# Small last tiles of layer 2 with their high and low parts side by side, and other numbers of warming products

## The chip, the core and the metric

The kernel runs on one core of one Trainium2 chip. The metric is the device time of one execution in microseconds (us), of which the median over several executions is given.

## The reference

Linear attention, then two mixture-of-experts layers over N = 2304 tokens of D = 512 features, with E = 8 experts of F = 1024 hidden features.

```python
kv = einsum('bhsd,bhse->bhde', k, v); out = einsum('bhsd,bhde->bhse', q, kv)
x = out / sqrt(mean(out*out) + 1e-6) * g_norm          # per head, then laid out as (N, D)

# layer 1: tokens with x @ w_skip > 0 alone
e = argmax(x @ w_gate); gate = softmax(x @ w_gate)[e]
x = x + gate * (relu(x @ w1[e]) @ w2[e])

# layer 2: the first 576 tokens of each expert, others give zero
e = argmax(x @ w_gate2); gate = softmax(x @ w_gate2)[e]
out = gate * (relu(x @ w1b[e]) @ w2b[e])
```

## The kernel before

**Layers and places.** Each layer sorts its experts by the number of their tokens and works them off in places 0 to 7. A place has a fixed size: in layer 2 these are 352, 384, 352, 328, 312, 304, 288 and 272 token rows (`L2.sizes`), cut into tiles of 128 rows, three to a place (`L.tiles[e][t]`). The third tiles have 96, 128, 96, 72, 56, 48, 32 and 16 rows. Tokens beyond a place's size would go to an overflow part.

**Precision by splitting.** Products run in fp32r. Each operand a is split into a high part, its fp32r rounding, and a low part, the difference. A product is then three: high x high, high x low and low x high, summed in PSUM. So there are `w1h`, `w1l`, `w2h`, `w2l`, the turned features `xth`, `xtl` and the hidden values `hth`, `htl` (two halves of the tile `ht`, the low half behind the high one).

**One place of layer 2.** GpSimd gathers the tokens' rows from `x_dram` (L466). TensorE transposes them (`features`, L1120); ScalarE and VectorE make the high and low part of what it wrote. `up` makes eight blocks f of 128 hidden features: twelve products each (L1143 to L1145) into one of three PSUM banks, TensorE going on to block f once the low part of block f-3 is made. For each block ScalarE makes the high part of a chunk of w2 (L609), then the hidden values' high part (L606, `hi_part`), and VectorE the low part of the chunk (L909) and of the hidden values (L904, `low_part`). `down` makes the results of a tile: for each of 8 blocks three products of 512 streamed columns (L1189 to L1191), with the hidden values as stationary, into one of two banks `Y`. ScalarE scales the result by the gate weight into `yrow` (L672, `result`), GpSimd scatters it to the output (L476).

**Order.** Each engine has its order written out, and semaphores join them. TensorE: `up` of place e, transposes for place e+1 (first half), tile 0, transposes (second half), tiles 1 and 2. ScalarE: `up`, then features and w1 of e+1 with the scaling of tile 0 in between, then the scaling of tiles 1 and 2; only then, since w2h and the hidden values are in use until then, the w2 chunks of place e+1. GpSimd: scatters of place e, then the gather of place e+2.

**Between the layers.** Layer 1's last rows go to `x_dram`, the logits come back from it, VectorE routes (`route`), and `place` on TensorE counts tokens, runs 12 warming products (`keep_warm`, a product of constants whose result nobody reads, two passes each, L1013), and makes the table of rows by place (L1107, 18 passes) from the one-hot rows `hot` (L809), which VectorE makes in three parts. Then it runs 22 warming products while the rows are gathered. Ahead of `place(L2)` stand 24 warming products. Layer 1 uses the same `place`.

## Time and profile before

| what | value |
|---|---|
| median of 3 runs | 579.35 us (578.01 to 580.75) |
| profiled execution | 579.63 us |
| its span, first to last instruction | 577.9 us |
| mean granted TensorE clock | 0.97 of full |
| TensorE matmuls busy | 544.4 us, 94% of the span |
| VectorE, ScalarE, GpSimd busy | 320.3, 276.2, 163.9 us |

Busy time of TensorE is that of products which overlap each other at their ends. PE is TensorE, PEld its loads of the stationary operand, DVE VectorE, ACT ScalarE, POOL GpSimd. A granted clock of 1.00 is 2.4 GHz, of 0.50 it is 1.2 GHz. An idle time says what ended it.

### The profile page before, as it was taken

How to read it: one execution, taken by the hardware profiler on the slowest of the kernel's cores; microseconds unless marked ns; L12 is line 12 of the kernel's file. 1: busy time of each engine (PE TensorE's matmuls, PEld its weight loads, DVE VectorE, ACT ScalarE, POOL GpSimd, SP SyncE). 2: the span in 40 equal slices, each digit the busy share in tenths (PEclk: the TensorE clock that was granted, in tenths of full speed). 3: DMA queues.
4: the chain of work that ended last, by engine and by line, in shares of the span. 5: the costliest groups of instructions: out<-in, count | busy, mean ns of one | idle time of the engine just before them, and what ended most of it. 6: DMA issues, size and time to landing. Idle time of an engine off the chain costs nothing.

```text
span 577.9 us, 10238 instructions
## 1 busy us (share of the span) xinstructions
PE 544.4 (94%) x4000; PEld 486.4 (84%) x4001; DVE 320.3 (55%) x661; ACT 276.2 (48%) x597; POOL 163.9 (28%) x163
## 2 busy tenths in 40 slices
PE   7689999999999999997689999999999999999993
PEld 7678779899999999997679889898987979797881
DVE  0114999868868877886345635355353627355410
ACT  1018962667757766863004635255353536354420
POOL 6002662353363264324130020130402113130101
PEclk9798998999999999999888999999999999999998
DMA  8995332797567576720129752735645361420000
GB/s 278 396 410 198 154 130 77 241 398 283 209 231 252 201 277 218 252 81 21 25 59 338 293 201 64 251 121 167 221 146 186 121 251 50 168 55 19 14 19 13
DMA packets 46805, 102.43 MB, mean 177 GB/s; under 512 B 11531, under 2 KB 11531, under 8 KB 46752
## 3 DMA queue, kind: packets, MB, share of 16 engines
q1 hardware_dynamic: 39328, 86.23, 41.6%
q0 software_dynamic: 5536, 15.41, 8.3%
q8 instruction: 35, 0.57, 0.4%
q10 hardware_dynamic: 1888, 0.07, 0.2%
q14 instruction: 18, 0.15, 0.1%
HBM read 89.70 MB, written 13.51 MB: 179 GB/s over the span
## 4 chain that ended last, share of the span: by engine, by line
PE 82%; DVE 8%; DMA 4%; issue 2%; ACT 1%; SPq 1%; POOL 0%; POOLq 0%; DVEq 0%
PE bank L1189 8%; PE bank L1157 8%; PE bank L1191 8%; PE bank L1190 8%; PE bank L1139 8%; PE bank L1144 7%; PE bank L1143 7%; PE bank L1145 7%; PE bank L1120 4%; PE bank L1159 3%; PE bank L1141 3%; PE bank L1174 3%; PE bank L1024 3%; DMA vin<-in_v 3%; PE bank L1067 2%
## 5 line engine op out<-in xcount | busy, mean ns | idle before, releaser
L909 DVE TENSOR_TENSOR w2l<-w2raw,w2h 128x512 fp32r<-128x512 f32 x128 | 88.4, 690 | 64.4 <-ACT w2h L609 61.8
L476 POOL DMA_INDIRECT out_rows<-yrow,rows_of x24 | 25.5, 1063 | 212.5 <-ACT yrow L672 198.4
L1143 PE MATMUL bank<-xt,w1h 128*128 128x352 f32 (+6 forms) x256 | 79.5, 311 | 0.0
L1144 PE MATMUL bank<-xt,w1h 128*128 128x352 f32 (+6 forms) x256 | 79.5, 311 | 0.0
L1145 PE MATMUL bank<-xt,w1l 128*128 128x352 f32 (+6 forms) x256 | 79.3, 310 | 0.0
L609 ACT CAST w2h<-w2raw 128x512 fp32r<-128x512 f32 x128 | 78.4, 613 | 0.0
L1189 PE MATMUL bank<-w2h,ht 128*128 128x512 f32 (+6 forms) x192 | 77.1, 401 | 0.0
L1190 PE MATMUL bank<-w2l,ht 128*128 128x512 f32 (+6 forms) x192 | 75.7, 394 | 0.0
L1191 PE MATMUL bank<-w2h,ht 128*128 128x512 f32 (+6 forms) x192 | 75.6, 394 | 0.0
L1157 PE MATMUL bank<-ht,w2h 128*128 128x384 f32 (+5 forms) x256 | 69.3, 353 | 0.6 <-DVE yt L930 0.6
L1139 PE MATMUL bank<-xt,w1h 128*128 128x384 f32 (+5 forms) x256 | 68.6, 351 | 0.3 <-DVE xt L961 0.3
L588 ACT CAST w1h<-w1raw 128x1024 fp32r<-128x1024 f32 x64 | 64.8, 1053 | 0.0
L442 POOL TENSOR_TENSOR w1l<-w1raw,w1h 128x1024 fp32r<-128x1024 f32 x16 | 39.0, 2453 | 83.5 <-ACT w1h L588 83.5
L895 DVE TENSOR_TENSOR w1l<-w1raw,w1h 128x1024 fp32r<-128x1024 f32 x48 | 58.1, 1240 | 7.4 <-ACT w1h L588 7.4
L1141 PE MATMUL bank<-xt,w1l 128*128 128x192 f32 (+5 forms) x256 | 61.6, 241 | 0.0
L1159 PE MATMUL bank<-ht,w2l 128*128 128x192 f32 (+5 forms) x256 | 61.5, 240 | 0.0
L672 ACT ACTIVATE yrow<-bank,gslot 128x512 f32<-128x512 f32 (+6 forms) x24 | 16.5, 687 | 94.2 <-PE bank L1191 94.2
L466 POOL DMA_INDIRECT rows<-x_dram,rows_of x40 | 46.9, 1172 | 42.2 <-DVE rows_of L827 30.6
L606 ACT ACTIVATE ht<-bank 128x352 fp32r<-128x352 f32 (+6 forms) x64 | 28.3, 442 | 52.8 <-PE bank L1145 52.8
L904 DVE SCALAR_TENSOR_TENSOR ht<-bank,ht 128x352 fp32r<-128x352 f32 (+6 forms) x64 | 31.7, 495 | 36.7 <-ACT ht L606 36.5
L1013 PE MATMUL bank<-ones,ident 128*128 128x128 f32 x304 | 44.9, 317 | 5.6 <-POOL ident L398 3.2
L1159 PEld LDWEIGHTS bank<-ht,w2l 128*128 128x128 f32 x256 | 48.9, 191 | 0.0
(140 smaller groups left out, 987.3 us busy)
## 6 DMA issues: line engine op xcount, KB each, us to landing
w1raw<-in_moe_w SPq DMA_DIRECT2D x16, 2048.0 KB, 9.4
w2raw<-in_moe_w SPq DMA_DIRECT2D x16, 2048.0 KB, 9.3
x_dram<-xa SPq DMA_DIRECT2D x6, 792.0 KB, 3.3
qin<-in_q SPq DMA_DIRECT2D x4, 1152.0 KB, 14.6
kin<-in_k SPq DMA_DIRECT2D x3, 1152.0 KB, 17.7
vin<-in_v SPq DMA_DIRECT2D x3, 1152.0 KB, 18.6
kin<-in_k SPq DMA_DIRECT2D x2, 576.0 KB, 5.6
vin<-in_v SPq DMA_DIRECT2D x2, 576.0 KB, 6.8
```

The costliest lines, as they stand in the source:

```text
L609: A.copy(w2h[:, f, :], w2raw[g % 2][:, f, :]).then_inc(w2_hi, 1)
L909: V.tensor_tensor(w2l[:, f, :], w2raw[g % 2][:, f, :], w2h[:, f, :].bitcast(F32), ALU.subtract)\
L1139: T.matmul(HID[f % 3][:, 0:2 * n].rearrange("p (s n) -> p s n", s=2), w1h[:, c, cols], xt[:, :, c, 0:n], start=(c == 0), stop=False)
L1141: last = T.matmul(ps, w1l[:, c, cols], xth[:, c, 0:n], start=False, stop=(c == KC - 1))
L1143: T.matmul(ps, w1h[:, c, cols], xth[:, c, 0:n], start=(c == 0), stop=False)
L1144: T.matmul(ps, w1h[:, c, cols], xtl[:, c, 0:n], start=False, stop=False)
L1145: last = T.matmul(ps, w1l[:, c, cols], xth[:, c, 0:n], start=False, stop=(c == KC - 1))
L1157: T.matmul(Y[d % 2][:, 0:2 * n].rearrange("p (s n) -> p s n", s=2), w2h[:, f, cols], ht[:, :, f, 0:n], start=(f == 0), stop=False)
L1159: last = T.matmul(Y[d % 2][:, 0:n], w2l[:, f, cols], hth[:, f, 0:n], start=False, stop=(f == FC - 1))
L1189: T.matmul(Y[r % 2][0:n, :], hth[:, f, s:s + n], w2h[:, f, :], start=(f == 0), stop=False)
L1190: T.matmul(Y[r % 2][0:n, :], hth[:, f, s:s + n], w2l[:, f, :], start=False, stop=False)
L1191: last = T.matmul(Y[r % 2][0:n, :], htl[:, f, s:s + n], w2h[:, f, :], start=False, stop=(f == FC - 1))
```

## The change

For the places of layer 2 whose third tile has at most 64 rows (`LOW`: places 4 to 7), the hidden values are laid out so that the third tile's high part (64 columns, `HALF`) and its low part (64 columns) lie side by side. One product with this stationary of 128 columns and w2h then gives high x high in PSUM partitions 0 to 63 and low x high in partitions 64 to 127. High x low stays a product of its own, with 64 stationary columns. ScalarE copies partitions 64 to 127 into the new tile `lows`, VectorE adds partitions 0 to 63, and the scaling reads the sum. In places 4 to 6 this scaling is issued within `up` of the next place, behind `hi_part(1)`; in place 7 at the end. VectorE's low part of the hidden values is made in two pieces in these places. The warming products ahead of `place(L2)` become 35 instead of 24, those within it 10 instead of 12.

```diff
--- before.py
+++ after.py
@@ -101,8 +101,13 @@
     w2raw = [at(f"w2raw{u}", (5 + 2 * u) * W, [P, FC, D]) for u in range(2)]
     xt = at("xt", R0, [P, 2, KC, NMAX], F32R)
     xth, xtl = xt[:, 0], xt[:, 1]
-    ht = at("ht", R0 + 2 * KC * NMAX * 4, [P, 2, FC, NMAX], F32R)
+
+
+    hx = at("hx", R0 + 2 * KC * NMAX * 4, [P, FC, 2 * NMAX], F32R)
+    ht = hx[:].rearrange("p f (s n) -> p s f n", s=2)
     hth, htl = ht[:, 0], ht[:, 1]
+    FULL = (L2.nt - 1) * P
+    assert 2 * FULL + P <= 2 * NMAX
     assert (2 * KC + 2 * FC) * NMAX * 4 <= R1 - R0
     L1.rows = [at(f"rows1_{u}", R1 + u * L1.nt * XW * 4, [P, L1.nt, XW]) for u in range(3)]
     L2.rows = [at(f"rows2_{u}", R1 + u * ROWS, [P, L2.nt, XW]) for u in range(2)]
@@ -113,6 +118,9 @@
 
     yt = at("yt", SM, [P, KC, L1.n])
     ypart = [at(f"ypart{u}", SM + (KC + u) * L1.n * 4, [P, L1.n]) for u in range(2)]
+
+    lows = at("lows", HS, [HALF, D])
+    assert D <= 4 * L1.n
     turn = at("turn", SM + (KC + 2) * L1.n * 4, [P, KC, P + E])
     assert (KC + 2) * L1.n * 4 + KC * (P + E) * 4 <= PS - SM
 
@@ -246,6 +254,7 @@
         hid_part, hid_sum = sem("hid_part"), sem("hid_sum")
         yt_done, yt_part, yt_sb = sem("yt_done"), sem("yt_part"), sem("yt_sb")
         back_done = sem("back_done")
+        low_sb, low_sum = sem("low_sb"), sem("low_sum")
         y_done, y_sb, y_out = sem("y_done"), sem("y_sb"), two("y_out")
         lgb_sb, lgd_in = sem("lgb_sb"), sem("lgd_in")
         ov_yback, ov_ytd, ov_ytsb, ov_yl = sem("ov_yback"), sem("ov_ytd"), sem("ov_ytsb"), sem("ov_yl")
@@ -292,6 +301,25 @@
             if g >= 1:
                 eng.wait_ge(w1_lo_pool, KC // 2 * min(g, E))
             eng.wait_ge(w1_lo, KC * (g + 1) - KC // 2 * min(g, E))
+
+        def stacked(L, e, t):
+
+            return L is L2 and L.tiles[e][t][1] <= HALF
+
+        LOW = [e for e in range(E) if stacked(L2, e, L2.nt - 1)]
+
+        def hidden_high(L, e, f, s, n):
+            return hx[:, f, s:s + n] if L is L2 and e in LOW else hth[:, f, s:s + n]
+
+        def hidden_low(L, e, f, s, n):
+            if L is L2 and e in LOW:
+                return hx[:, f, FULL + HALF:FULL + HALF + n] if s == FULL else hx[:, f, FULL + P + s:FULL + P + s + n]
+            return htl[:, f, s:s + n]
+
+        def low_pieces(L, e):
+
+            n = L.sizes[e]
+            return [(0, FULL), (FULL, n - FULL)] if L is L2 and e in LOW else [(0, n)]
 
         def turned_ps(L, e, i):
 
@@ -603,7 +631,7 @@
                 def hi_part(f):
                     act.wait_ge(hid_sum if L is L1 else hid_done, FC * g + f + 1)
                     hidden = hs[f % 2] if L is L1 else HID[f % 3]
-                    A.activation(hth[:, f, 0:n], hidden[:, 0:n], ACT.Relu).then_inc(hid_hi, 1)
+                    A.activation(hidden_high(L, e, f, 0, n), hidden[:, 0:n], ACT.Relu).then_inc(hid_hi, 1)
 
                 for f in range(FC):
                     A.copy(w2h[:, f, :], w2raw[g % 2][:, f, :]).then_inc(w2_hi, 1)
@@ -614,6 +642,8 @@
                             hi_part(f - 1)
                     else:
                         hi_part(f)
+                        if f == 1 and e - 1 in LOW:
+                            result(e - 1, L.nt - 1)
                 if L is L1:
                     hi_part(FC - 1)
 
@@ -639,6 +669,25 @@
             def exps(n):
                 act.wait_ge(shifted, n)
                 A.activation(ex[:], sh[:], ACT.Exp).then_inc(exped, 1)
+
+            def lows_beside(e, t):
+                i = e * L2.nt + t
+                act.wait_ge(y_done, i + 1)
+                A.copy(lows[:], Y[(L2.results + i) % 2][HALF:P, :]).then_inc(low_sb, 1)
+
+            def result(e, t):
+                i = e * L2.nt + t
+                r = L2.results + i
+                act.wait_ge(y_done, i + 1)
+                act.wait_ge(y_out[r % 2], 16 * (r // 2))
+                if t == 0:
+                    act.wait_ge(gslot_sb, L2.nt * (e + 1))
+                n = L2.tiles[e][t][1]
+                come = Y[r % 2]
+                if stacked(L2, e, t):
+                    act.wait_ge(low_sum, LOW.index(e) + 1)
+                    come = lows
+                A.activation(yrow[r % 2][0:n, 0:D], come[0:n, :], ACT.Copy, scale=gslot[0:n, i:i + 1]).then_inc(y_sb, 1)
 
             exps(1)
             split_w1(0, range(KC))
@@ -661,25 +710,18 @@
             for e in range(E):
                 up(L2, e)
 
-                def result(t):
-                    i = e * L2.nt + t
-                    r = L2.results + i
-                    act.wait_ge(y_done, i + 1)
-                    act.wait_ge(y_out[r % 2], 16 * (r // 2))
-                    if t == 0:
-                        act.wait_ge(gslot_sb, L2.nt * (e + 1))
-                    n = L2.tiles[e][t][1]
-                    A.activation(yrow[r % 2][0:n, 0:D], Y[r % 2][0:n, :], ACT.Copy,
-                                 scale=gslot[0:n, i:i + 1]).then_inc(y_sb, 1)
-
                 for half in range(2):
                     if e + 1 < E:
                         features(L2, e + 1, half)
                         split_w1(L2.first + e + 1, range(half * KC // 2, (half + 1) * KC // 2))
                     if half == 0:
-                        result(0)
+                        result(e, 0)
                 for t in range(1, L2.nt):
-                    result(t)
+                    if stacked(L2, e, t):
+                        lows_beside(e, t)
+                    else:
+                        result(e, t)
+            result(E - 1, L2.nt - 1)
 
         @block.vector
         def _(dve):
@@ -901,8 +943,10 @@
                 def low_part(f):
                     hidden = hs[f % 2] if L is L1 else HID[f % 3]
                     dve.wait_ge(hid_hi, FC * g + f + 1)
-                    V.scalar_tensor_tensor(htl[:, f, 0:n], hidden[:, 0:n], 0.0,
-                                           hth[:, f, 0:n].bitcast(F32), ALU.max, ALU.subtract).then_inc(hid_lo, 1)
+                    for s, m in low_pieces(L, e):
+                        last = V.scalar_tensor_tensor(hidden_low(L, e, f, s, m), hidden[:, s:s + m], 0.0,
+                                                      hidden_high(L, e, f, s, m).bitcast(F32), ALU.max, ALU.subtract)
+                    last.then_inc(hid_lo, 1)
 
                 for f in range(FC):
                     dve.wait_ge(w2_hi, FC * g + f + 1)
@@ -1000,6 +1044,11 @@
                     for half in range(2):
                         features(L2, e + 1, half)
                         split_w1(L2.first + e + 1, range(half * KC // 2, (half + 1) * KC // 2))
+                if e in LOW:
+                    dve.wait_ge(low_sb, LOW.index(e) + 1)
+                    n = L2.tiles[e][L2.nt - 1][1]
+                    V.tensor_tensor(lows[0:n, :], Y[(L2.results + e * L2.nt + L2.nt - 1) % 2][0:n, :], lows[0:n, :],
+                                    ALU.add).then_inc(low_sum, 1)
             for w in range(2):
                 dve.wait_ge(y_out[w], 16 * (LAST // 2))
             overflow.run(L2, overflow_math)
@@ -1098,7 +1147,7 @@
                     .then_inc(offs_done, 1)
                 T.matmul(cnt_ps, ones[:], here(0), start=True, stop=False)
                 T.matmul(cnt_ps, ones[:], here(1), start=False, stop=True).then_inc(cnt_done, 1)
-                keep_warm(Y[0], 12)
+                keep_warm(Y[0], 12 if L is L1 else 10)
                 T.matmul(tab_ps[:, 0:E * L.nt], ones[:], beyond[:, 0:E * L.nt], start=True, stop=False)
                 pe.wait_ge(spread_sb, n)
                 for t in range(NT):
@@ -1182,13 +1231,24 @@
                     pe.wait_ge(y_sb, L.results + i - 1)
                 r = L.results + i
                 s, n = L.tiles[e][t]
+                if stacked(L, e, t):
+                    T.matmul(Y[r % 2][:, :], hx[:, 0, s:s + P], w2h[:, 0, :], start=True, stop=False)
+                    for f in range(FC):
+                        T.matmul(Y[r % 2][0:HALF, :], hidden_high(L, e, f, s, HALF), w2l[:, f, :],
+                                 start=False, stop=False)
+                        if f >= 1:
+                            last = T.matmul(Y[r % 2][:, :], hx[:, f, s:s + P], w2h[:, f, :],
+                                            start=False, stop=(f == FC - 1))
+                    last.then_inc(y_done, 1)
+                    return
                 for f in range(FC):
                     if t == 0:
                         pe.wait_ge(hid_lo, FC * g + f + 1)
                         pe.wait_ge(w2_lo, FC * g + f + 1)
-                    T.matmul(Y[r % 2][0:n, :], hth[:, f, s:s + n], w2h[:, f, :], start=(f == 0), stop=False)
-                    T.matmul(Y[r % 2][0:n, :], hth[:, f, s:s + n], w2l[:, f, :], start=False, stop=False)
-                    last = T.matmul(Y[r % 2][0:n, :], htl[:, f, s:s + n], w2h[:, f, :], start=False, stop=(f == FC - 1))
+                    high, low = hidden_high(L, e, f, s, n), hidden_low(L, e, f, s, n)
+                    T.matmul(Y[r % 2][0:n, :], high, w2h[:, f, :], start=(f == 0), stop=False)
+                    T.matmul(Y[r % 2][0:n, :], high, w2l[:, f, :], start=False, stop=False)
+                    last = T.matmul(Y[r % 2][0:n, :], low, w2h[:, f, :], start=False, stop=(f == FC - 1))
                 last.then_inc(y_done, 1)
 
             overflow = Overflow(pe, "pe")
@@ -1253,7 +1313,7 @@
             turned_back(E - 1, E - 1)
             overflow.run(L1, overflow_products)
 
-            keep_warm(TR[0], 24)
+            keep_warm(TR[0], 35)
             place(L2)
             for half in range(2):
                 features(L2, 0, half)
```

## Rows read from the trace of the kernel before

**Rows 1.** The page, part 4: the chain that ended last, by engine.

```profile
PE 82%; DVE 8%; DMA 4%; issue 2%; ACT 1%; SPq 1%; POOL 0%; POOLq 0%; DVEq 0%
```

**Rows 2.** The chain in order of time, hand-over: start us, us, what.

```profile
287.86 5.32 PE bank L1013 x24
...
293.43 2.23 PE bank L1107 x18
```

**Rows 3.** Timeline, layer 2's results: start us, us, engine, line, operation, stationary, streamed.

```profile
475.11 0.40 PE L1191 MATMUL bank<-w2h,ht 128*56 128x512 f32 x1
475.11 0.19 PEld L1143 LDWEIGHTS bank<-xt,w1h 128*128 128x128 f32 x1
475.35 0.30 PE L1143 MATMUL bank<-xt,w1h 128*128 128x304 f32 x1
...
562.52 0.39 PE L1191 MATMUL bank<-w2h,ht 128*128 128x512 f32 x1
...
562.74 0.40 PE L1189 MATMUL bank<-w2h,ht 128*16 128x512 f32 x1
...
568.06 0.39 PE L1191 MATMUL bank<-w2h,ht 128*16 128x512 f32 x1
```

**Rows 4.** Timeline, last scaling: start us, us; in brackets idle us, releaser.

```profile
568.49 0.68 ACT L672 ACTIVATE yrow<-bank,gslot 16x512 f32<-16x512 f32 x1 [4.86 <-PE bank L1191]
```

**Rows 5.** Groups of instructions by form: busy us, mean ns, idle before.

```profile
L736 DVE TENSOR_TENSOR xa<-bank,rstd 128x512 f32<-128x512 f32 x18 | 12.4, 691 | 0.6
...
L553 ACT COPY qt<-bank 128x512 f32<-128x512 f32 x18 | 10.6, 587 | 1.9 <-PE bank L1052 1.9
...
L904 DVE SCALAR_TENSOR_TENSOR ht<-bank,ht 128x384 fp32r<-128x384 f32 x8 | 4.5, 558 | 7.1 <-ACT ht L606 7.1
...
L904 DVE SCALAR_TENSOR_TENSOR ht<-bank,ht 128x272 fp32r<-128x272 f32 x8 | 3.5, 442 | 2.3 <-ACT ht L606 2.2
```

**Rows 6.** Timeline, place 7, two hidden blocks on ScalarE.

```profile
545.73 0.40 ACT L606 ACTIVATE ht<-bank 128x272 fp32r<-128x272 f32 x1 [0.61 <-PE bank L1145]
...
547.25 0.40 ACT L606 ACTIVATE ht<-bank 128x272 fp32r<-128x272 f32 x1 [0.61 <-PE bank L1145]
```

**Rows 7.** Timeline from place 4's last result to the transposes for place 6.

```profile
475.55 0.69 ACT L672 ACTIVATE yrow<-bank,gslot 56x512 f32<-56x512 f32 x1 [4.87 <-PE bank L1191]
...
478.90 0.43 ACT L606 ACTIVATE ht<-bank 128x304 fp32r<-128x304 f32 x1 [0.75 <-PE bank L1145]
...
481.76 1.28 POOL L466 DMA_INDIRECT rows<-x_dram,rows_of  x1 [0.30 <-issue]
...
488.79 0.81 PE L1120 MATMUL bank<-ident,rows 128*128 128x128 f32 x4
```

**Rows 8.** Landings by tile rows: the gather issued at 481.76; 440 to 530 us.

```profile
DMA to landing us min/median/max: 3.0/3.0/3.0
...
DMA to landing us min/median/max: 2.7/3.6/4.3
```

**Rows 9.** Stretches: us, busy (instructions) by engine, granted clock, DMA share, GB/s.

```profile
272.90:275.20 2.30, 0.00 (x0) 0.00 (x0) 1.28 (x5) 0.00 (x0) 0.32 (x1) 1.00 0.00 0
276.90:280.20 3.30, 3.30 (x18) 3.30 (x17) 0.00 (x0) 0.00 (x0) 0.17 (x1) 0.51 0.08 27
...
282.60:286.40 3.80, 0.00 (x0) 0.00 (x0) 2.44 (x8) 0.32 (x1) 0.00 (x0) 1.00 0.14 8
287.00:293.70 6.70, 6.70 (x34) 6.70 (x33) 5.84 (x16) 0.00 (x0) 0.00 (x0) 0.50 0.17 4
...
304.10:307.40 3.30, 3.30 (x17) 3.16 (x16) 1.82 (x4) 2.02 (x5) 0.82 (x1) 0.50 0.73 216
```

**Rows 10.** Timeline, hand-over, the one-hot rows of layer 2's table.

```profile
289.67 2.69 DVE L809 TENSOR_TENSOR hot<-lo,lane 128x768 fp32r<-128x768 f32 x3
```

**Rows 11.** The chain in order of time, the same place of layer 1.

```profile
90.62 2.78 PE bank L1013 x24
...
95.18 0.95 PE bank L1107 x6
```

## The prediction

> **What bounds the kernel now.** I read the page's chain first, the work that ended last: 82% of it is TensorE [rows 1]. So the end is set by how many products TensorE streams, except in the hand-over between the layers. There I read the chain in order of time. TensorE counts the tokens, then comes a row of 24 passes, the 12 warming products, with 5.32 us, then the 18 passes of the table with 2.23 us [rows 2]; only behind the table can rows be gathered for layer 2. The reader is to see that warming products, which compute nothing, stand on the chain here, because they lie ahead of the table on TensorE's queue. Last I read layer 2 on the timeline: the last expert's third tile has 16 rows, yet its products follow each other as slowly as those of a full tile [rows 3].
>
> The profiled execution took 579.63 us with a span of 577.9, so 1.7 us lie around the span; the median of the runs is 579.35. I sum against 579.63 and take the 0.3 off at the end.
>
> **Step 1, the small tiles.** Of the sizes 352, 384, 352, 328, 312, 304, 288, 272 the third tile has at most 64 rows in places 4 to 7 (56, 48, 32, 16). Each costs 24 products of 512 columns: in place 7 from 562.74 to 568.06, 23 steps of 0.231 us [rows 3]. The step from the last product of 128 stationary columns to the first of 16 is 0.22, that from 56 columns back to 128 is 0.24 [rows 3]. So the streamed columns set the time, and the width of the stationary, or a change of it, costs nothing that shows. A stationary of 128 columns loads in 0.19, less than a step [rows 3]. The change streams 16 products for 24: 4 tiles x 8 x 0.231 = 7.4 us gained, all on the path.
> No row shows 64 and 128 columns taking turns product by product. I take 0 for it, as the boundaries are the nearest rows. The upper bound is a full stop at each of the 14 switches a tile (56 in all): the tail of a product, 0.40 - 0.23 = 0.17, and a load no longer hidden, 0.19, together 0.36. A gain from it is excluded: both shapes stream 512 columns.
> The Trainium skill, TensorEngine Tiling (Array Packing), Key Properties, says that changing the tiling mode drains TensorE. If 64 columns were a mode of their own, this change would pay that full stop at every switch; the steps at the boundaries show no drain.
>
> **Step 2, the last result.** After the last product ScalarE scaled the 16 rows in 0.68 [rows 4]. Now ScalarE first copies the low half out of PSUM (0.587 for 128x512), VectorE adds it (0.691 for a 128x512 operation that reads PSUM) [rows 5], then comes the scaling. Fewer rows don't shorten such work, as the 0.68 for 16 rows shows. With two hand-overs of some 0.03: +1.3 us, once, on the path; bounds 1.2 and 1.5.
>
> **Step 3, places 4 to 6.** Here ScalarE's copy takes the place of its scaling, VectorE's sum runs while ScalarE prepares the next expert's first weight chunk, and the scaling moves behind hidden block 1 of the next expert. VectorE's low part of 272 columns (0.442) becomes two: 256 columns at 0.425 and 16 to 56 columns at 0.18 to 0.22, by the slope between 272 and 384 columns, 1.04 ns a column [rows 5]. With the weights' low part, of the size of the 0.69 operation, that is 1.30 to 1.34 us a block, against 1.52 in which TensorE makes one at 272 columns [rows 6]. ScalarE idles 0.61 of each such block [rows 6], so the inserted scaling (0.69) is made up in little over one, and TensorE needs a low part only three blocks later. I take 0, hidden under TensorE's products; without that cover it is 0.2 us for each of 32 blocks, 6 us.
> Queued behind the moved scaling is GpSimd: its scatter of the third tile, and behind this the gather for the expert two places on. In place 4 the scaling began at 475.55; now it can begin when the high part of block 1 is done, 478.90 + 0.43 = 479.33, so 3.8 us later [rows 7]. The last of the three gathers was issued at 481.76 and landed 3.0 later [rows 7, 8]; TensorE asked for these rows at 488.79 [rows 7], so 4.0 us were spare. Place 5 repeats the pattern within 0.2 us. It still fits, by 0.2 us. Landings in this stretch range from 2.7 to 4.3 [rows 8]; at 4.3 TensorE would wait 1.1 in each place. I take +0.1 in all, bounds 0 and 2.2.
>
> **Step 4, warming.** TensorE idled from 272.9 to 275.2, then began the first 24 warming products at the 2.4 GHz level and was at 1.2 GHz from 276.9 to 280.2 (granted 0.51) [rows 9]. It is back at full when it idles 3.8 us from 282.6, and again stands at 0.50 from 287.0 to 293.7, just where the 12 products lie [rows 9]. They cost 5.32 there, and 2.78 in the same place of layer 1, at 2.4 GHz [rows 2, 11]: 0.44 against 0.23 each. So the 11 added products add 2.5 us to the first row, all in the idle stretch: its end moves from 282.5 to 285.0, 1.4 ahead of the counts at 286.4. They cost 0 under this idling; had they no such cover, 2.5. (All 35 at 1.2 GHz would take 15.5 us, to 290.8, and be 4.4 late.)
> What they may buy: in layer 1 the last six table passes followed the one-hot rows at once and took 0.95 us [rows 11]. Here the one-hot rows are done at 289.67 + 2.69 = 292.36 [rows 10], the table at 293.43 + 2.23 = 295.66 [rows 2]. At 2.4 GHz it would be done at 293.4: a gain of 2.3. If the clock falls where it fell before, two products fewer gain 0.9, and the table gives some back, as more of it runs slow; if it also stays down longer, the table takes at most double, 2.2 more, so it loses up to 1.3. An idle stretch of 2.3 us stood before the first fall; the new one is 1.4, with 1.4 of thin counting products behind it (to 287.86), so I can't call the clock kept. I take -1.0, between -2.3 and +1.3 and near what the two products alone give. The transposes that follow ran at 0.50 from 304.1 to 307.4 [rows 9]; kept at full they give up to 1 us more.
>
> **Sum.** 579.63 - 7.4 + 1.3 + 0.1 - 1.0 = 572.6; less 0.3 for the median and rounded, 572.4.
>
> **Rivals.**
> (a) Each switch between 64 and 128 columns stops TensorE. It decides alone: the other steps leave 7.0 us to lose, so from 0.13 us a switch the kernel is slower; at 0.36 it is 56 x 0.36 = 20 us, so 592. For it: no row has such turns. Against it: the boundaries at 0.22 and 0.24. Chance 0.04.
> (b) The warming gives nothing, +0.5 in place of -1.0, and the gathers come late, +1: 572.4 + 1.5 + 0.9 = 574.8; with both at their far ends 577. For it: the length of the thin stretch, and 0.2 us spare. Against it: the third gather, the one that counts, landed quicker (3.0) than the median of 3.6 [rows 8]. Chance 0.15.
> (c) The clock stays up through the hand-over and over the transposes: 572.4 - 1.3 - 0.8 = 570.3. For it: only 1.4 us are wholly idle. Chance 0.12.
> (d) VectorE becomes the bound in places 4 to 7 and gives 6 us back: 578.4, no difference. It needs 0.2 us a block more than I have. Chance 0.04.
> The forecast itself, 571.0 to 574.2, has 0.65.
>
> **How the numbers follow.** The time is the forecast's, 572.4. The range 570.2 to 575.2 takes the forecast, most of (c) and most of (b), some 0.8. About 0.5% (2.9 us) is what a measurement of this kernel tells from no change. Below 576.5 lie the forecast, (c) and most of (b): 0.91. Within 0.5% lie (d) and the rest of (b): 0.05. Slower is (a): 0.04.
>
> **What would show it.** Step 1: 32 products fewer in layer 2's results, steps of 0.23 also between 64 and 128 columns, third tiles of 3.7 us in place of 5.5. Step 2: a copy and a sum between the last product and the last scaling, 1.3 us. Step 3: no idle TensorE ahead of the transposes in places 5 and 6, VectorE still waiting for ScalarE in each block. Step 4: the first warming row ends near 285, and the table, counted from the counts, comes 0.4 to 2.3 us sooner. The prediction is wrong if steps of 0.3 or more appear between 64 and 128 columns, if the table comes later, or if TensorE waits for gathered rows.

## The result, and the profile after

The changed kernel takes 571.02 us in the median of 4 runs (569.68 to 572.24), beside 579.02 for the kernel before (578.01 to 580.75). The ratio is 0.9851, with a 95% interval of 0.982 to 0.9881: 8.0 us faster by the medians, where 572.4 (6.6 faster, reckoned from these runs) was forecast. The forecast's own sum was a gain of 7.0. The ratio is taken apart from the medians, so the two give somewhat different microseconds: 8.6 by the ratio here. The profiled executions differ by more, 579.63 and 569.68, since some of each is its own. The changed one comes to the counts between the layers 1.8 us earlier, and of the change only the 11 added warming products lie before them, with TensorE idle behind them. The spans differ by 9.95 us, and the parts read below add up to that within 0.1: 1.8 ahead of the counts, 2.2 from there to the first product of layer 2, 7.4 in the four small tiles, less 1.4 at the end.

First the page of the changed kernel. Its span is 9.9 us shorter and TensorE's busy time 10.4; the shares of the chain are within a point of those before [rows 1], so the bound is the same.

```profile
span 568.0 us, 10250 instructions
...
PE 534.0 (94%) x3986; PEld 482.6 (85%) x3987; DVE 323.9 (57%) x697; ACT 278.4 (49%) x601; POOL 163.1 (29%) x163
...
PE 81%; DVE 8%; DMA 4%; issue 2%; ACT 1%; SPq 1%; POOL 0%; POOLq 0%; DVEq 0%; ACTq 0%
```

**The tiles.** The timeline in place 4 shows the last product of the full tile (L1251), the first of 128 stationary columns with both parts (L1235), and then products of 64 (L1237) and 128 (L1240) columns in turn.

```profile
465.60 0.39 PE L1251 MATMUL bank<-w2h,hx 128*128 128x512 f32 x1
465.83 0.39 PE L1235 MATMUL bank<-w2h,hx 128*128 128x512 f32 x1
...
466.06 0.63 PE L1237 MATMUL bank<-w2l,hx 128*64 128x512 f32 x2
...
466.52 0.40 PE L1240 MATMUL bank<-w2h,hx 128*128 128x512 f32 x1
...
466.76 0.39 PE L1237 MATMUL bank<-w2l,hx 128*64 128x512 f32 x1
466.76 0.19 PEld L1240 LDWEIGHTS bank<-w2h,hx 128*128 128x128 f32 x1
466.99 0.39 PE L1240 MATMUL bank<-w2h,hx 128*128 128x512 f32 x1
```

The reader is to see the starts: 465.60, 465.83, 466.06, 466.52 (two products on), 466.76, 466.99. The step is 0.23 at each switch of width, as within a tile of one width [rows 3]. TensorE's products fall from 576 in layer 2's results to 544 (3 x 160 and 64). The chain in order of time has the transposes of places 5, 6 and 7 at these starts:

```profile
452.51 0.97 PE bank L1169 x6
...
483.13 0.93 PE bank L1169 x6
...
513.03 0.91 PE bank L1169 x6
```

So the periods are 30.62 and 29.90 us. From the first product of a place to that of the next, places 4, 5 and 6 last 30.63, 30.54 and 29.84 us; before they lasted 32.49, 32.42 and 31.68. That is 1.86, 1.88 and 1.84 us each, and the forecast was 8 x 0.231 = 1.85. In place 7, from its first product (539.45 before, 529.91 now) to the end of its last (568.47 and 557.07), it is 1.86.

**The last result.** The end of the same timeline, where the kernel before had one scaling behind the last product [rows 4]:

```profile
556.66 0.40 PE L1240 MATMUL bank<-w2h,hx 128*128 128x512 f32 x1
557.09 0.58 ACT L676 COPY lows<-bank 64x512 f32<-64x512 f32 x1 [3.00 <-PE bank L1240]
557.71 0.68 DVE L1050 TENSOR_TENSOR lows<-bank,lows 16x512 f32<-16x512 f32 x1 [14.51 <-ACT lows L676]
558.50 0.72 ACT L690 ACTIVATE yrow<-lows,gslot 16x512 f32<-16x512 f32 x1 [0.83 <-DVE lows L1050]
```

The last product ends at 557.07 by the chain. Copy, sum and scaling start at 557.09, 557.71 and 558.50; so the scaling starts 1.43 us after the product's end, against 0.02 before: +1.4. From the product's end to the end of the span it is 10.9 us against 9.5. Behind the sum ScalarE idles 0.1 us, where the prediction had 0.03 for each hand-over.

**Queued behind the moved scaling.** The timeline of place 5, and the landings of the last gather for place 6 (issued at 479.30) and for place 7 (509.51):

```profile
473.41 0.71 ACT L690 ACTIVATE yrow<-lows,gslot 56x512 f32<-56x512 f32 x1
...
473.55 0.54 DVE L947 SCALAR_TENSOR_TENSOR hx<-bank,hx 128x256 fp32r<-128x256 f32 x2 [0.48 <-ACT hx L634]
...
479.30 1.28 POOL L494 DMA_INDIRECT rows<-x_dram,rows_of  x1 [0.30 <-issue]
...
482.97 0.55 PE L1169 MATMUL bank<-ident,rows 128*128 128x128 f32 x3
```

```profile
DMA to landing us min/median/max: 3.1/3.1/3.1
...
DMA to landing us min/median/max: 3.2/3.2/3.2
```

Counted from the first product of place 5, ScalarE's scaling starts 3.7 us later than before, and the last gather for place 6 is issued 3.4 later, where the prediction had 3.8. VectorE's two low parts take 0.54 together, where one of 304 columns took 0.475, and it still waits for ScalarE (0.48). The rows for place 6 landed at 482.4 and TensorE asked at 482.97 without a wait; those for place 7 landed at 512.7 and were asked for at 512.87. So 0.6 and 0.2 us were spare, where it had been 4.0 for place 6 [rows 7, 8].

**The hand-over.** Stretches of the changed kernel, columns as in [rows 9]; then the first warming row within the table's part and the table from the chain, and the one-hot rows from the timeline.

```profile
271.70:273.60 1.90, 0.00 (x0) 0.00 (x0) 1.25 (x5) 0.00 (x0) 0.00 (x0) 1.00 0.00 0
273.80:282.00 8.20, 8.01 (x70) 7.81 (x70) 0.04 (x1) 0.00 (x0) 1.73 (x2) 1.00 0.26 44
282.10:284.60 2.50, 0.00 (x0) 0.00 (x0) 2.29 (x8) 0.32 (x1) 0.00 (x0) 1.00 0.00 0
284.70:286.30 1.60, 1.60 (x15) 1.60 (x16) 1.46 (x7) 0.00 (x0) 0.00 (x0) 1.00 0.04 10
286.40:289.70 3.30, 3.30 (x19) 3.30 (x17) 3.13 (x9) 0.00 (x0) 0.00 (x0) 0.51 0.32 3
289.90:299.80 9.90, 7.28 (x65) 7.09 (x65) 4.10 (x18) 0.38 (x3) 5.10 (x5) 1.00 0.32 84
300.10:303.30 3.20, 3.19 (x17) 2.92 (x16) 1.72 (x4) 1.86 (x5) 0.96 (x1) 0.51 0.84 259
```

```profile
285.68 3.61 PE bank L1062 x20
...
289.54 2.25 PE bank L1156 x18
...
287.88 2.69 DVE L851 TENSOR_TENSOR hot<-lo,lane 128x768 fp32r<-128x768 f32 x3
```

TensorE's first row of warming products runs from 273.7 to 281.8 at full clock and then idles 2.8 us until the counts at 284.62, against 3.9 before. The clock falls again, but for half as long: 3.4 us from 286.5, where before it stood at 0.50 for 6.8 us from 287.0 [rows 9]. The 10 products take 3.61 us instead of 5.32 for 12 [rows 2], and the table is done at 291.79, 1.2 us after the last one-hot rows (287.88 + 2.69 = 290.57). Counts to table done: 7.2 us against 9.2. Counts to the first transposes: 14.8 against 17.0. The transposes then ran at 0.51 as before.

### The profile page after: what moved, and what is told of

It is laid out like the page before. It is cut to its first block, busy times and chain, and to the rows that moved or that the text cites. A ratio compares the mean times of both kernels' runs of the same rounds, so it can differ in the third digit from the quotient of the medians.

```text
span 568.0 us, 10250 instructions
## 1 busy us (share of the span) xinstructions
PE 534.0 (94%) x3986; PEld 482.6 (85%) x3987; DVE 323.9 (57%) x697; ACT 278.4 (49%) x601; POOL 163.1 (29%) x163
## 4 chain that ended last, share of the span: by engine, by line
PE 81%; DVE 8%; DMA 4%; issue 2%; ACT 1%; SPq 1%; POOL 0%; POOLq 0%; DVEq 0%; ACTq 0%
PE bank L1206 8%; PE bank L1188 8%; PE bank L1249 7%; PE bank L1193 7%; PE bank L1192 7%; PE bank L1194 7%; PE bank L1251 7%; PE bank L1250 7%; PE bank L1169 4%; PE bank L1208 3%; PE bank L1190 3%; PE bank L1223 3%; DMA vin<-in_v 3%; PE bank L1073 3%; PE bank L1116 2%
## 5 line engine op out<-in xcount | busy, mean ns | idle before, releaser
L1206 PE MATMUL bank<-hx,w2h 128*128 128x384 f32 (+5 forms) x256 | 69.3, 353 | 0.6 <-DVE yt L974 0.6
L1249 PE MATMUL bank<-w2h,hx 128*128 128x512 f32 (+2 forms) x160 | 64.4, 403 | 0.0
L1251 PE MATMUL bank<-w2h,hx 128*128 128x512 f32 (+2 forms) x160 | 63.1, 394 | 0.0
L1250 PE MATMUL bank<-w2l,hx 128*128 128x512 f32 (+2 forms) x160 | 63.1, 394 | 0.0
L1208 PE MATMUL bank<-hx,w2l 128*128 128x192 f32 (+5 forms) x256 | 61.5, 240 | 0.0
L947 DVE SCALAR_TENSOR_TENSOR hx<-bank,hx 128x256 fp32r<-128x256 f32 (+3 forms) x96 | 33.8, 379 | 35.5 <-ACT hx L634 35.3
L634 ACT ACTIVATE hx<-bank 128x352 fp32r<-128x352 f32 (+6 forms) x64 | 28.3, 442 | 51.3 <-PE bank L1194 51.1
L690 ACT ACTIVATE yrow<-bank,gslot 128x512 f32<-128x512 f32 (+2 forms) x20 | 13.8, 688 | 74.7 <-PE bank L1251 74.7
L1208 PEld LDWEIGHTS bank<-hx,w2l 128*128 128x128 f32 x256 | 48.9, 191 | 0.0
L1190 PEld LDWEIGHTS bank<-xt,w1l 128*128 128x128 f32 x256 | 48.9, 191 | 0.0
```

Source lines behind the costliest of these rows:

```text
L1190: last = T.matmul(ps, w1l[:, c, cols], xth[:, c, 0:n], start=False, stop=(c == KC - 1))
L1206: T.matmul(Y[d % 2][:, 0:2 * n].rearrange("p (s n) -> p s n", s=2), w2h[:, f, cols], ht[:, :, f, 0:n], start=(f == 0), stop=False)
L1208: last = T.matmul(Y[d % 2][:, 0:n], w2l[:, f, cols], hth[:, f, 0:n], start=False, stop=(f == FC - 1))
L1249: T.matmul(Y[r % 2][0:n, :], high, w2h[:, f, :], start=(f == 0), stop=False)
L1250: T.matmul(Y[r % 2][0:n, :], high, w2l[:, f, :], start=False, stop=False)
L1251: last = T.matmul(Y[r % 2][0:n, :], low, w2h[:, f, :], start=False, stop=(f == FC - 1))
```

## The experiments

All were timed beside the kernel before on the same chip. The hand-over is told as the time from TensorE's counts to the first product of layer 2, read from each one's timeline (19.1 us in the first profile of the changed kernel, 21.3 before), with the length of the low clock at the counts or the table. It is one profiled execution of each kernel.

**The changed kernel again.**

> The changed kernel once more, as the neighbour on the same chip of the three others. Theory (tiles 7.4 us gained, last result 1.4 lost, warming 1 to 2 gained): 1.2 to 1.5% under the kernel before, 7 to 9 us. From counts to first transposes between 14.8 us (clock high for part of it) and 16.5.

Measured: 570.69 us against 578.96, ratio 0.9873 (0.9847 to 0.9898); hand-over 19.6 us, counts to first transposes 15.0. As expected: 8.3 us by the medians and 7.4 by the ratio, after 8.0 and 8.6 in the first result.

**The tiles alone.**

```diff
-                keep_warm(Y[0], 12 if L is L1 else 10)
+                keep_warm(Y[0], 12)
-            keep_warm(TR[0], 35)
+            keep_warm(TR[0], 24)
```

> The warming products at their old numbers (24 and 12), the tiles as changed. Theory: 4 x 8 x 0.231 = 7.4 gained and 1.4 lost at the end, so 6.0 us under the kernel before (ratio 0.990), and the stretch from counts to first transposes as before, some 17.0 us. Rival (the tiles give more, and the warming nothing): 8 us under (0.986). Rival (what the 0.2 us of spare time for the gathers hides): TensorE waits for rows here too, the same in both.

Measured: 574.25 us, ratio 0.9908 (0.9878 to 0.9938), so 5.3 us by the ratio (3.6 to 7.1); hand-over 21.5 us, with 16.6 from the counts to the transposes. Places 4 to 6 last 30.63, 30.54 and 29.84 us, to the hundredth as in the changed kernel. The 6.0 of the theory lies in the interval, the 8 of the rival not.

**The warming alone.**

> The kernel before with 35 and 10 warming products. Theory: 1.0 to 2.3 us under the kernel before (ratio 0.996 to 0.998), all of it between the counts and the first transposes: 14.8 to 16.1 us in place of 17.0. Rival (the fall of the clock is only moved, and the 2.2 us of the one execution were chance): 0.9 us at most, 16.1 or more. In both the first row of warming products ends before the counts.

Measured: 576.73 us, ratio 0.9974 (0.9953 to 0.9994), so 1.5 us by the ratio (0.3 to 2.7); hand-over 19.1 us, counts to transposes 15.3. The first row of warming products ended before the counts. The rival falls: 15.3 is under its 16.1. The two halves, 5.3 and 1.5, are 6.8 by the ratios, the whole is 7.4 and 8.6; their intervals are too wide to say more, and the split is read from the profiles.

**Which of the two numbers.** One run with 35 and 12 products, one with 24 and 10, both with the tiles as changed.

```diff
-                keep_warm(Y[0], 12 if L is L1 else 10)
+                keep_warm(Y[0], 12)
```

> The changed kernel with 12 products within the table's part again, 35 ahead of it. Theory (the longer row keeps the clock up for longer, the shorter one takes products off the path): two products back cost 0.45 to 0.9 us, so 571.1 to 571.8 beside the changed kernel's 570.7 and the 574.3 of the tiles alone; counts to first product of layer 2 some 20 us (19.2 and 19.6 with 35 and 10, 21.3 and 21.5 with 24 and 12). Rival (only the two products count, 0.9 on the path, and the longer row does nothing): 573.5, counts to first product 21 or more.

```diff
-            keep_warm(TR[0], 35)
+            keep_warm(TR[0], 24)
```

> The changed kernel with 24 products ahead of the table's part again, 10 within it. Theory: TensorE idles 3.9 us again, the clock stays low for 6.8 us in place of 3.4, and two fewer products give 0.9 of it back: 573.3 us, counts to first product 20.5 to 21. Rival (only the two products count): as the changed kernel, 570.7 to 571.2.

Measured: 571.45 us (ratio 0.9868, 0.9831 to 0.9905) with 35 and 12, 572.54 (0.9896, 0.9849 to 0.9942) with 24 and 10. Total times don't part them from each other or from the changed kernel. The hand-overs do:

| products | executions | counts to first product of layer 2, us | low clock at the counts or table, us |
|---|---|---|---|
| 24 and 12 | before, tiles alone, before again | 21.3, 21.5, 21.9 | 6.8, 6.8, 10.2 |
| 24 and 10 | short row alone | 21.0 | 6.8 |
| 35 and 12 | long row alone | 20.0 | 3.4 |
| 35 and 10 | seven | 18.5, 18.5, 19.0, 19.1, 19.1, 19.1, 19.6 | 3.4 in four, 6.8 in three |

The seven are the changed kernel twice, the warming alone, and four of the versions below. In the changed kernel's two executions the clock fell at 286.5, within the 10 products, for 3.4 us. In the other five it fell at 291.0 to 292.7, in the table or just behind it, so that the 10 products ran at full clock.

What TensorE did before differs in the same way. In the two, the row of 35 ran at full clock, ended early and left 2.8 and 3.2 us idle ahead of the counts. In the five, the clock was low for 3.4 us within the row itself, which so took longer and left 1.1 to 1.3. The timelines of the changed kernel and of the warming alone show it, each with the row and then the counts:

```profile
273.73 8.08 PE L1062 MATMUL bank<-ones,ident 128*128 128x128 f32 x70 [2.10 <-issue]
...
284.62 0.40 PE L1145 MATMUL bank<-incl,tri 128*128 128x16 f32 x2 [2.82 <-DVE incl L824]
```

```profile
275.01 9.49 PE L1013 MATMUL bank<-ones,ident 128*128 128x128 f32 x70 [2.58 <-issue]
...
285.60 0.39 PE L1096 MATMUL bank<-incl,tri 128*128 128x16 f32 x2 [1.10 <-DVE incl L782]
```

With 24 products, and in the long row alone, TensorE idled 2.6 to 5.2 us ahead of the counts, and the clock fell ahead of the counts or between them and the last of the 10 or 12 products. So with a long idle stretch the fall came before the table in all seven executions, and with a short one, the run of both stretches filled included, in none of six. No edit chose between the two ways the row of 35 ran; up to there these kernels do the same work.

How the gain is split between the two numbers depends on the order. From 24 and 12 (mean 21.6) the longer row alone gives 1.6 us and the two products fewer then 1.0; the other way round the fewer products give 0.6 and the longer row 2.0. The steps between stand on one execution each, against a spread of 1.1 us within the seven, so the split is rough; the whole, 21.6 to 19.0, is not.

**The kernel before again.**

> The kernel before once more, for a second profile of its hand-over. With 24 and 12 warming products two profiles have 21.3 and 21.5 us from the counts to the first product of layer 2, with 35 and 10 seven profiles have 18.5 to 19.6. Theory (the numbers of warming products set it): 21 or more, clock low for 6.8 us or more in this stretch. Rival (each execution has its own luck with the clock, and 21.3 and 21.5 were bad luck twice): under 20.

Measured: 580.26 us in one run; hand-over 21.9 us, clock low from 283.5 for 10.2 us. The rival falls: all three with 24 and 12 are above all seven with 35 and 10, by 1.7 us at the least, an order that luck alone would give in 1 of 120 cases.

**Both idle stretches filled**, on top of the small tile in the middle (below).

```diff
-            keep_warm(TR[0], 35)
+            keep_warm(TR[0], 41)
-                keep_warm(Y[0], 22)
+                keep_warm(Y[0], 22 if L is L1 else 30)
```

> The small tile in the middle, 41 products ahead of the table's part and 30 behind the table in layer 2 (35 and 22 before), so that TensorE idles under 0.6 us in each stretch. Theory (the clock falls because of the idle stretches): no low clock between the counts and the first product of layer 2, or one of them less; counts to first product 17.0 to 18.5 in place of 18.5 (small tile in the middle) to 19.6; total 568.5 to 569.5. Rival (what matters is the thin counting and table products, which can't be filled): low stretches as before, and the longer rows come late for the gathered rows by up to 1.2 us: 570 to 571.

Measured: 570.27 us, ratio 0.9845 (0.9814 to 0.9877); hand-over 18.8 us. That is no gain on the 18.5 of the small tile in the middle, on which it is built, and the clock was low as often. The theory, one low stretch fewer, missed. Its stretches: the 10 products, the table, what follows it, the rest of the 30 products, the transposes.

```profile
286.00:288.50 2.50, 2.50 (x24) 2.49 (x23) 2.26 (x9) 0.00 (x0) 0.00 (x0) 1.00 0.33 9
288.60:291.80 3.20, 2.43 (x18) 2.31 (x18) 3.07 (x7) 0.00 (x0) 0.00 (x0) 0.93 0.07 1
291.20:294.40 3.20, 3.20 (x17) 3.20 (x17) 2.47 (x12) 0.00 (x0) 0.62 (x1) 0.53 0.00 0
294.70:299.90 5.20, 5.20 (x48) 5.20 (x48) 0.45 (x3) 0.00 (x0) 3.98 (x5) 0.99 0.61 156
300.10:303.90 3.80, 3.11 (x26) 2.68 (x24) 2.00 (x5) 2.52 (x8) 1.00 (x1) 1.00 0.78 224
```

```profile
289.34 2.78 PE L1158 MATMUL bank<-spread,hot 128*128 128x24 f32 x18 [0.74 <-DVE hot L853]
```

The row of 41 reached up to the counts, and the clock stayed up over the 10 products; then TensorE had to wait 0.74 us for VectorE's one-hot rows, and the clock fell at 291.4, within the last six of the table's 18 passes. Ahead of that fall lie this short wait and passes of 24 columns and fewer, not a long idle stretch. So half of the rival is right: filling idle time doesn't prevent this fall. That the thin passes cause it is not shown, as no run changed them. The transposes ran at full clock here, as they did in five others with 22 products. And once the 10 products run at full clock, TensorE waits for VectorE's one-hot rows (0.74 here, 0.81 to 0.83 in the five), so VectorE then sets when the table can be done.

**The scaling moved further.**

```diff
-                        if f == 1 and e - 1 in LOW:
+                        if f == 4 and e - 1 in LOW:
```

> The changed kernel with the moved scaling behind hidden block 4 instead of block 1 of the next place. GpSimd's last scatter, and the gathers behind it, start 3 blocks later: 5.0 us in place 5 (1.68 a block) and 4.7 us in place 6. In the changed kernel the last gathered rows for place 6 landed at 479.30 + 3.1 = 482.4 against 482.97 when TensorE asked for them, those for place 7 at 509.51 + 3.2 = 512.7 against 512.87. Theory (0.6 and 0.2 us of spare time): TensorE waits 4.4 and 4.5 us for rows, 9 us in all, 579.6. Rival (the gather is not needed until later, or POOL has other slack): under 2 us.

Measured: 589.55 us, ratio 1.017 (1.0129 to 1.0211): slower than the kernel before, and some 19 us slower than the changed one. The row of the waits says who waited for what, how long in all, how often, and the longest:

```profile
PE bank L1169 <- DMA rows<-x_dram,rows_of: 13.5, 2, 9.4
```

The mechanism is the one expected, the size is not: 13.5 us of waits in place of 9. The second wait is 4.1, near the 4.5 expected, and its gather (issued at 528.46, with no such load ahead) landed in 2.8. The first is 9.4, and timeline and chain show what differs. The second weights for a later place are issued at 485.43, and the last gather only behind them; it lands 8.2 us after its issue, where in the changed kernel it needed 3.1 ahead of them. That the load is what holds it up fits these three landings, but no run moved the load alone.

```profile
485.43 0.37 SPq L353 DMA_DIRECT2D w2raw<-in_moe_w  x1
485.90 0.93 POOL L494 DMA_INDIRECT rows<-x_dram,rows_of  x1 [0.30 <-issue]
...
485.90 8.18 DMA rows<-x_dram,rows_of
...
494.12 1.79 PE bank L1169 x6
...
496.63 0.43 PE bank L1250
```

```profile
484.00:488.00 4.00, 0.69 (x5) 0.43 (x4) 1.24 (x4) 0.42 (x1) 2.21 (x3) 0.90 0.62 138
488.00:492.00 4.00, 0.00 (x0) 0.00 (x0) 0.00 (x0) 0.00 (x0) 0.00 (x0) 0.50 0.94 300
492.00:496.00 4.00, 1.88 (x7) 1.10 (x7) 0.46 (x1) 0.83 (x5) 0.00 (x0) 0.50 0.66 234
```

While TensorE waited (4 us each row; clock is the third number from the end) its clock fell to 0.50, so that the products behind the wait step by 0.43 instead of 0.23. Places 5 and 6 last 43.13 and 37.14 us, 12.6 and 7.3 longer: in each the wait and some 3.2 more, lost at the low clock.

**Like widths together.**

```diff
-                        if f >= 1:
-                            last = T.matmul(Y[r % 2][:, :], hx[:, f, s:s + P], w2h[:, f, :],
-                                            start=False, stop=(f == FC - 1))
+                    for f in range(1, FC):
+                        last = T.matmul(Y[r % 2][:, :], hx[:, f, s:s + P], w2h[:, f, :],
+                                        start=False, stop=(f == FC - 1))
```

> The changed kernel, in the small tiles first the one product of 128 stationary columns, then all eight of 64, then the seven of 128: 2 switches of width a tile in place of 14. Theory (a switch costs nothing): steps of 0.23 us throughout, places 4 to 6 last 30.63, 30.54 and 29.84 us as in the changed kernel, total 570.7 within 1 us. Rival (each of the 14 switches costs something that the 0.23 us step hides in rounding, up to 0.01 us each): places shorter by 0.12 us at most.

Measured: 571.86 us, ratio 0.988 (0.983 to 0.993); places 4 to 6 last 30.62, 30.57 and 29.87. Twelve switches fewer a tile shorten no place by more than 0.01 us: a switch of width costs nothing that can be measured here.

**VectorE's low part in five pieces.**

```diff
-            return [(0, FULL), (FULL, n - FULL)] if ...
+            return [(c, HALF) for c in range(0, FULL, HALF)] + [(FULL, n - FULL)] if ...
```

> The changed kernel with VectorE's low part of the first 256 columns in four pieces of 64 in place of one, in places 4 to 7. By the slope, 4 x 0.22 for 0.42 us: 0.46 us more a block, so VectorE needs 1.8 us a block against TensorE's 1.68 (place 5) to 1.52 (place 7), and falls behind by 1 to 2.2 us over eight blocks. Theory (TensorE asks for low parts three blocks later, 4.5 us): nothing, 570.7 within 1 us, places 4 to 6 as long as before. Rival (VectorE's pace sets the place): places 5 to 7 longer by 1 to 2 us each, 574 to 576.

Measured: 571.82 us, ratio 0.9876 (0.9829 to 0.9922); places 4 to 6 last 30.63, 30.54 and 30.02 us. No effect on the total that can be told; the 0.18 more in place 6 go with a wait of 0.2 us of TensorE for gathered rows, seen in no other version but the later scaling, so the spare time was used up there. But it didn't test what it was made for, as the load was much smaller than reckoned:

```profile
540.13 0.70 DVE L947 SCALAR_TENSOR_TENSOR hx<-bank,hx 128x64 fp32r<-128x64 f32 x5 [0.22 <-ACT hx L634]
...
540.75 0.68 DVE L953 TENSOR_TENSOR w2l<-w2raw,w2h 128x512 fp32r<-128x512 f32 x1
...
L947 DVE SCALAR_TENSOR_TENSOR hx<-bank,hx 128x64 fp32r<-128x64 f32 x32 | 4.9, 217 | 1.2 <-ACT hx L634 1.1
```

Five pieces take 0.70 us together, though each is listed with 0.217; the operation behind them starts 0.62 after the first. TensorE never waited for VectorE here, so the three blocks of slack were not tried.

**The small tile in the middle.** In places 4 to 7 the small tile is made second, and its copy, sum and scaling run under the full tile that now comes last.

```diff
+        def tile_at(L, e, k):
+            return (0, 2, 1)[k] if L is L2 and e in LOW else k
...
-                        if f == 1 and e - 1 in LOW:
-                            result(e - 1, L.nt - 1)
...
-                    else:
-                        result(e, t)
-            result(E - 1, L2.nt - 1)
+                    result(e, t)
```

> The changed kernel, but in places 4 to 7 the small tile is made second and the full tile last, and its scaling follows at once within its place. Theory of the last result: copy and sum (1.3 to 1.4 us) leave the path, as TensorE works 5.5 us on the full tile meanwhile; so 1.4 us under the changed kernel, and product end to last scaling is 0.02 as in the kernel before. GpSimd gets its last scatter 3.6 us sooner, so the gathers for places 6 and 7 have 4 us to spare again in place of 0.5. Rival (the end is set by the last transfers, not by ScalarE's chain): no difference to the changed kernel. Rival (VectorE is in the middle of w1 work when the small tile is done, ScalarE waits for the sum and then holds up the next expert's first w2 chunk): places 5 to 7 longer, up to 1 us each.

Measured: 569.64 us, ratio 0.9851 (0.9826 to 0.9876), against 570.69 for the changed kernel in the same rounds; the intervals overlap. The profile shows the mechanism:

```profile
551.99 0.58 ACT L679 COPY lows<-bank 64x512 f32<-64x512 f32 x1 [3.01 <-PE bank L1243]
...
552.61 0.68 DVE L1052 TENSOR_TENSOR lows<-bank,lows 16x512 f32<-16x512 f32 x1 [8.95 <-ACT lows L679]
...
553.40 0.72 ACT L694 ACTIVATE yrow<-lows,gslot 16x512 f32<-16x512 f32 x1 [0.83 <-DVE lows L1052]
...
557.58 0.69 ACT L694 ACTIVATE yrow<-bank,gslot 128x512 f32<-128x512 f32 x1 [3.45 <-PE bank L1254]
```

Copy, sum and scaling are done at 554.1 while TensorE streams the full tile; the last scaling starts 0.03 after the last product's end at 557.55, and from there the span has 9.6 us, against 10.9. That is 1.3 of the 1.4 expected. The last gather for place 6 is issued 3.4 us sooner, counted from the first product of place 5 (476.37 - 469.96 against 479.30 - 469.53). Places 4 to 6 last 30.64, 30.54 and 29.86 us, so the rival of a held-up weight chunk is out. This is the fastest version run, by 1 us against the changed kernel, which total times alone don't prove.

## Why the prediction was right, and where it was off

The median of 571.02 us lies in the range of 570.2 to 575.2, but at the lower edge of the forecast's own 571.0 to 574.2, and the second timing, 570.69, lies below that. The mechanisms were the ones forecast; the size of one was not.

**Step 1** held: 7.4 us forecast, 1.86, 1.88, 1.84 and 1.86 us measured in the four tiles. A turn of widths at every product costs nothing that shows, as the two boundaries of [rows 3] had it. With it rival (a) is out. The Trainium skill, TensorEngine Tiling (Array Packing), Key Properties, has a change of tiling mode drain TensorE; neither the steps of 0.23 nor the grouped order show a drain, so these widths either don't change the mode or change it for nothing, and the runs don't tell which.

**Step 2** held: +1.3 forecast, +1.4 measured, and taking it off the path again gave 1.3 back.

**Step 3** held. In the changed kernel TensorE waited for no rows, and VectorE was no bound: two pieces take 0.07 us more than one, and rival (d), which needed 0.2 more a block than reckoned, is out. The spare time had been put at 0.2 us in each place and was 0.6 and 0.2. The bound given for a late landing, a wait of 1.1 us in each place, was never tried by the change itself. The later scaling shows what lies past it: some 5 us more of delay in each place cost some 19 us, through one gather behind the weight load and the fallen clock, which no term of the prediction priced.

**Step 4** is the term that was mis-sized. It forecast -1.0, between -2.3 and +1.3, up to the table, and up to 1 us more for the transposes outside the sum. From the counts to the end of the table the three executions with 24 and 12 took 9.1 us in the mean and the seven with 35 and 10 took 7.2, so -2.0; the transposes give another half. By the whole hand-over it is 21.6 against 19.0, so -2.6. (By total times of the warming alone it is 1.5, interval 0.3 to 2.7.) The step that failed is the choice of "if the clock falls where it fell before, two products fewer gain 0.9" as the likely case. The clock did fall in every execution, so the doubt whether it would be kept was right. But with 35 products ahead it fell for 3.4 us in place of 6.8 or more, or so late that the 10 products ran at full clock, and both cases, for which the prediction had no price, gave 1.7 to 2.3 up to the table, where "kept" was worth 2.3.

Rival (c), with a chance of 0.12, came true in effect in two of the seven executions: the clock fell at 292.2 and 292.7, behind the table, where only warming products ran, and was up again for the transposes. These took 3.8 us to the first product of layer 2 in five of the seven and 4.3 to 4.9 in the other two and in those with 24 and 12.

One sign also failed: the first row was to end near 285. It did so, 1.1 to 1.3 us ahead of the counts, in five executions; in the two of the changed kernel it ran at full clock and ended near 282.

**Sum.** 7.4 - 1.4 + 2.6 = 8.6 by the profiles, where the forecast's sum was 7.0; the medians give 8.0 and 8.3 us. The 1.6 between the two sums is step 4.

## What to carry to other kernels

Two products that share what is streamed can be one if their stationaries fit side by side, and the split of the result costs a copy and a sum: put these under a later tile, never behind the last one. Where a result is issued later, follow the queue behind it to the next load, and see not just how many tenths of a microsecond are spare but what transfer starts next, since behind that one a gather took 8.2 us instead of 3.1. A clock that falls is not an on-off term: how long it is low and over which instructions is the price, and several profiles of the same kernel are needed to read it.

## What the runs showed of the hardware that was not expected

Five VectorE operations of 64 columns in a row, with no wait between them, took 0.70 us together though each is listed with 0.217; two of 256 and 48 columns took 0.54 where 0.424 and 0.198 are listed. Sums of listed durations overstate the first by 55% and the second by 15%.

The clock fell although TensorE was listed as busy nearly throughout: at 291.4 in the run with the idle stretches filled, behind a wait of 0.74 us and most of the 18 table passes of 24 columns.

The seven executions with 35 and 10 products, the same program in this part, had hand-overs from 18.5 to 19.6 us; the two in which the clock fell within the 10 products are at 19.1 and 19.6. These two also had the longest idle stretch ahead of the counts, 2.8 and 3.2 us, as their row of 35 products ran wholly at full clock.
